# A later request for the last token matrix, and one more rounding on ScalarE

## The edit

In the steps 0 and 5 of the mixing, TensorE asked for both token matrices and both parts of z at the head of the step. It now asks for the first pair at the head, and for the second pair behind the first block of nine products. The high part of the third block of `Z3` is rounded by ScalarE and no longer by VectorE; ScalarE thus does the blocks 1 and 2, VectorE the block 0 and all three rests.

```diff
-            def z3_middle(b):
-
-                act.wait_ge(s_rank.sem, s_rank.at(b, 2))
-                a.activation(Z3[:, P:2 * P], rank_bank[1][0:3 * R, 0:P], ACT.Copy).then_inc(s_z3_mid.sem, 1)
+            def z3_later(b, kd):
+
+                act.wait_ge(s_rank.sem, s_rank.at(b, kd + 1))
+                a.activation(Z3[:, kd * P:(kd + 1) * P], rank_bank[kd][0:3 * R, 0:P], ACT.Copy)\
+                    .then_inc(s_z3_later.sem, 1)
...
                 rows_of_x(b, C - 1)
-                z3_middle(b)
+                z3_later(b, 1)
+                z3_later(b, 2)
...
                 z3_high(b, 0)
                 z3_rest(b, 0)
                 z3_rest(b, 1)
-                z3_high(b, 2)
                 z3_rest(b, 2)
...
+            def factors(b, s, j):
+
+                pe.wait_ge(s_tok_lo.sem, s_tok_lo.at(b, 2 * s + j + 1))
+                pe.wait_ge(s_z_lo.sem, s_z_lo.at(b, 2 * s + j + 1))
...
                 for j in range(2):
-                    m = 2 * s + j
-                    pe.wait_ge(s_tok_lo.sem, s_tok_lo.at(b, m + 1))
-                    pe.wait_ge(s_z_lo.sem, s_z_lo.at(b, m + 1))
                     if s in (0, C - 1):
-                        continue
+                        break
+                    factors(b, s, j)
                     mix_block(s, 0, j)
                     mix_block(s, 1, j).then_inc(s_mix.sem, 1)
...
+                factors(b, s, 0)
                 if s == 0:
                     pe.wait_ge(s_hid_sb.sem, s_hid_sb.at(b, 2 * F))
                 mix_block(s, 0, 0)
+                factors(b, s, 1)
                 mix_block(s, 0, 1).then_inc(s_mix.sem, 1)
```

More of the change, by code:

```diff
@@ L270, in token_mixer_program @@
         s_rank = sem("s_rank", KD)
-        s_z3_hi = sem("s_z3_hi", KD - 1)
-        s_z3_mid = sem("s_z3_mid", 1)
+        s_z3_hi = sem("s_z3_hi", 1)
+        s_z3_later = sem("s_z3_later", KD - 1)
         s_z3 = sem("s_z3", KD)
@@ L1197, in z3_rest @@
             def z3_rest(b, kd):
-                if kd == 1:
-                    dve.wait_ge(s_z3_mid.sem, s_z3_mid.at(b, 1))
+                if kd:
+                    dve.wait_ge(s_z3_later.sem, s_z3_later.at(b, kd))
                 else:
-                    dve.wait_ge(s_z3_hi.sem, s_z3_hi.at(b, kd // 2 + 1))
+                    dve.wait_ge(s_z3_hi.sem, s_z3_hi.at(b, 1))
                 cols = slice(kd * P, (kd + 1) * P)
```

## The program it belongs to

```python
# 1: a linear attention with a complex decay per token
S_re, S_im = (new_re + kv, new_im)          # new = a_t * S, kv = k_t v_t^T
y[:, :, t] = np.einsum('bhd,bhde->bhe', q[:, :, t], S_re)
# 2: low-rank token mixing, then an MLP
h = xt @ U @ V
u = x + h.transpose(0, 2, 1)
x = u + np.maximum(u @ w_ch1, 0.0) @ w_ch2
# 3: rotation, token mixing with two 768 x 768 matrices, channels
theta = x @ w_theta
zr, zi = x * np.cos(theta), x * np.sin(theta)
y = np.einsum('ts,bsd->btd', w_tok_r, zr) + np.einsum('ts,bsd->btd', w_tok_i, zi)
u = x + y
out = u + np.maximum(u @ w_ch, 0.0)
```

## Where the time went without the edit

| | |
|---|---|
| median of 3 runs | 758.82 us (756.59 to 760.95) |
| profiled execution | 759.31 us, span 757.5 us |
| TensorE matmul busy | 730.7 us, 96% |
| TensorE weight load busy | 713.1 us, 94% |
| VectorE busy | 499.0 us, 66% |
| ScalarE busy | 402.2 us, 53% |
| GpSimd busy | 222.9 us, 29% |
| share of the chain that ended last | PE 85%, DVE 7%, ACT 3% |
| PE idle before products, released by Z of L1204 | 0.7 us, 4 times |
| PEld idle, released by tok of L545 | 1.7 us, 4 times |

### Profiler output for the unedited kernel

One profiled execution on the slowest core, in us unless ns is written; L12 is line 12 of the kernel. 1 busy time (PEld: TensorE's weight loads), 2 busy tenths in 40 slices (PEclk: granted clock), 3 DMA queues, 4 the chain that ended last, 5 costly groups with the idle time before them and its releaser, 6 DMA issues.

```text
span 757.5 us, 13620 instructions
## 1 busy us (share of the span) xinstructions
PE 730.7 (96%) x5214; PEld 713.1 (94%) x5214; DVE 499.0 (66%) x901; ACT 402.2 (53%) x873; POOL 222.9 (29%) x176
## 2 busy tenths in 40 slices
PE   4698999999999999999999999999999999999998
PEld 4598899999999999999999999999999999999998
DVE  8797498797478578687468758697448831225544
ACT  7875557754465466664464547673454631223431
POOL 0024672624410062423420062322530010123450
PEclk9998999999999999999999999999999999999999
DMA  8685710100347830100256850010236840000121
GB/s 309 192 204 152 246 37 1 64 1 4 102 126 209 247 131 1 45 20 0 65 142 186 209 203 15 2 62 1 63 97 170 243 162 1 0 1 1 42 63 63
DMA packets 42736, 73.50 MB, mean 97 GB/s; under 512 B 8784, under 2 KB 23376, under 8 KB 42672
## 3 DMA queue, kind: packets, MB, share of 16 engines
q1 hardware_dynamic: 42384, 72.23, 32.1%
q10 hardware_dynamic: 288, 0.39, 0.3%
HBM read 48.96 MB, written 4.72 MB: 71 GB/s over the span
## 4 chain that ended last, share of the span: by engine, by line
PE 85%; DVE 7%; ACT 3%; DMA 2%; issue 2%; SPq 1%; DVEq 0%
PE bank L1320 81%; DMA region<-stream 1%; PE bank L1361 1%; PE bank L1434 1%; PE bank L1525 1%; PE bank L1393 1%; DVE logr L927 1%; DVE logr L923 1%; DVE qk_third L1058 1%; DVE stream L1072 0%; DMA stream<-in_a 0%; DVE phasor L916 0%; DVE logr L973 0%; DVE hT L1217 0%; DVE Z L1204 0%
## 5 line engine op out<-in xcount | busy, mean ns | idle before, releaser
L1320 PE MATMUL bank<-hT,w_sb 128*128 128x384 f32 x864 | 165.0, 336 | 0.0
L1320 PE MATMUL bank<-uT,w_sb 128*128 128x384 f32 x864 | 164.5, 337 | 0.0
L1320 PE MATMUL bank<-tok,z 128*128 128x384 f32 x864 | 158.7, 337 | 0.6
L1320 PEld LDWEIGHTS bank<-hT,w_sb 128*128 128x128 f32 x864 | 151.2, 188 | 0.2 <-DVE hT L1217 0.2
L1320 PEld LDWEIGHTS bank<-uT,w_sb 128*128 128x128 f32 x864 | 150.1, 188 | 1.1 <-ACT uT L766 0.5
L1320 PEld LDWEIGHTS bank<-tok,z 128*128 128x128 f32 x864 | 149.3, 188 | 1.7 <-POOL tok L545 1.7
L1217 DVE SCALAR_TENSOR_TENSOR hT<-bank,hT 128x384 fp32r<-128x384 f32 x96 | 52.7, 549 | 66.8 <-ACT hT L753 66.4
L753 ACT ACTIVATE hT<-bank 128x384 fp32r<-128x384 f32 x96 | 46.2, 482 | 73.9 <-PE bank L1320 73.8
L545 POOL TENSOR_TENSOR tok<-tok_low,tok 128x768 fp32r<-128x768 f32 x20 | 38.1, 1906 | 86.8 <-ACT tok L788 86.8
L553 POOL TENSOR_TENSOR x_sb<-uT 128x384 f32<-128x384 f32 x24 | 25.0, 1070 | 95.2 <-DVE uT L1211 62.7
L520 POOL TENSOR_TENSOR logr<-stream 128x384 f32<-128x384 f32 x18 | 15.5, 861 | 103.8 <-DMA stream<-in_a 103.8
(11 more groups left out here) (188 smaller groups left out, 1335.4 us busy)
## 6 DMA issues: line engine op xcount, KB each, us to landing
tok_low<-in_w_tok SPq DMA_DIRECT2D x20, 384.0 KB, 3.8
stream<-in_a SPq DMA_DIRECT2D x19, 384.0 KB, 5.6
stream<-in_qk SPq DMA_DIRECT2D x16, 384.0 KB, 3.9
scale<-in_w_tok SPq DMA_DIRECT2D x16, 384.0 KB, 4.2
w_raw<-in_w SPq DMA_DIRECT2D x12, 384.0 KB, 7.5
region<-qk SPq DMA_DIRECT2D x16, 256.0 KB, 3.3
region<-stream SPq DMA_DIRECT2D x15, 256.0 KB, 3.5
qk_third<-in_qk SPq DMA_DIRECT2D x8, 384.0 KB, 4.3
```

The costliest lines, as they stand in the source:

```text
L1320: return t.matmul(o, lhsT, rhs, start=start, stop=stop, is_transpose=turned)
```

## Forecast, written ahead of the run

The prediction took TensorE to bound the kernel at both changed places. It summed 758.8 - 0.56 (mixing waits) - 0.1 (Z) to about 758.1 us, range 756.3 to 759.9 us.

## On the chip

Run time stayed within half a per cent, down by 0.32%.

The kernel after takes 756.68 us (median of 21 runs, 754.49 to 759.42), the kernel before 759.47 us (21 runs, 756.25 to 762.62). The ratio is 0.9968, with a 95% interval of 0.9955 to 0.998: faster by 0.32%, that is 2.8 us in the medians and 1.5 to 3.4 us in the interval. The profiled execution of after took 758.80 us with a span of 757.1 us, at a granted clock of 0.993 as before.

What follows compares the result with a forecast made beforehand.

Steps and rivals of the forecast that it cites:

- main term: Last mixing step of each batch: a 0.14 us gap between TensorE's products closes, 4 x 0.14 = 0.56 us in all.
- the wait would vanish, with time to spare: Last mixing step: second token matrix asked for 1.57 us later, at about 740.1, long after it is ready at 738.43.
- the hole: Last batch, before the last mixing step: 0.14 us without a product, 738.55 to 738.69; same in all four batches, 0.56 us.
- Z would give almost nothing: Third block's rounding moved to ScalarE: 0 to 0.1 us a batch, taken as 0.03, 0.1 us in all.
- waits amid the products could break the stream of weight loads: Counter-case in the changed mixing steps: some 0.1 us lost at each of eight places, ending at 759.0 us; slower: 0.03.

## Afterwards

### Why the prediction was right in its direction and mis-sized its main term

The main cause of the measured gain is that the last of the six mixing steps no longer asks for its last token matrix before its first product. GpSimd finishes that matrix's rest at 738.4 us in the last batch. TensorE's weight load needed it at about 738.2 us and paused 0.43 us, in each of four batches. With the waits moved and nothing else, the last batch from the 45 products ahead of its mixing to the end went from 63.02 to 62.63 us, exactly as with the whole change. With the old waits, and the matrix made ready 1 us earlier by giving one subtraction to VectorE, it was 62.63 us too. The gain is 0.39 us a batch, 1.56 us over four batches; rounding one more block of Z on ScalarE adds 0.03 us a batch at the most.

**That the wait would vanish, with time to spare: right.** The forecast was that nine products, some 1.57 us, would stand between the request for the first and the second matrix. In the profile after, 126 products run as one piece. With GpSimd computing the last matrix's rest twice, so that it came 1.9 us later than now, the pause returned, behind the nine products, and was 0.61 us: the new order has about 1.3 us of slack.

**What the hole was worth: wrong by a factor of 2.8, the step that failed.** The forecast took the hole in the chain, from 738.55 to 738.69 us, as the whole cost: 4 x 0.14 = 0.56 us. It measured 4 x 0.39 = 1.56 us. (The forecast also took the 36 products ahead of the hole for a part of the last mixing step; they are the step before it. Nothing in its sum hangs on that.) The records of the products overlap: one lasts 0.336 us, while the next starts (21.87 - 0.336) / 125 = 0.172 us behind it. A piece of the chain thus ends 0.336 us after its last product's start, and the next product would have started 0.164 us before that end. The delay of the first product is 0.14 + 0.16 = 0.30 us. The second product behind the pause then starts 738.94 - 738.69 = 0.25 us after the first, not 0.172, which gives some 0.08 us more, and together that is 0.38 us. The timeline of the kernel before has these two starts:

```profile
738.69 0.41 PE L1320 MATMUL bank<-tok,z 128*128 128x384 f32 x1
738.94 0.85 PE L1320 MATMUL bank<-tok,z 128*128 128x384 f32 x4
```

The weight load's idle time, 0.43 us, stood in the same trace and was nearly the right price. The run with the last rest computed twice separates the two: a pause of 0.61 us in the weight loads with 0.29 us between the products cost 0.57 us.

The Trainium skill says in Perfetto Trace Analysis, section Tensor Engine Instruction (MATMUL, LD_WEIGHTS), that the end time of a TensorE record is estimated from the instruction's size, not observed. The traces here agree as far as they go: records of 0.336 us follow each other every 0.172 us, and a hole of 0.14 us between them cost 0.39 us. The section Identifying the Most-Contended Engine judges TensorE by the arithmetic that it does and by the busy share of its weight loads, and not by that of the products. The traces here agree: in the microsecond from 738 to 739 us before the change, the products were busy 0.86 and the weight loads 0.57. The 0.43 us without a weight load come near the cost of 0.39 us, the 0.14 us without a product do not.

**That Z would give almost nothing: right.** The forecast was 0 to 0.1 us a batch, taken as 0.03, since the first MLP product (`up`) waits for ScalarE's first rounding of u, which hangs on the first block of Z, and that was not touched. With Z changed alone, the stretch from the last products ahead of Z to the 45 ahead of the mixing was 75.58 us in place of 75.61, and the ratio of the times 1.0009 (0.9987 to 1.0031). With the whole change the third product of Z and V followed the other two directly, the first weight load of the first MLP product still came 1.68 us after VectorE's first rounding, as before, and the pause changed its releaser from VectorE's rest of Z (0.45 us) to ScalarE's rounding of u (0.41 us).

**That waits amid the products could break the stream of weight loads, for 0.1 us at each of eight places: it didn't happen.** With the waits for the second matrix behind the ninth product of the last step, the last two steps and the channel products, 126 in all, take 21.87 us. With all waits at the head of the step, and the last matrix ready early, the same 126 take 21.86 us.

**The sum.** Forecast were 758.1 us, a gain of 0.7 us on the 758.8 us of three runs, within a range of 756.3 to 759.9 us. The measured 756.68 us lie inside, 0.4 us above the lower end. That is no merit of the sum: the range was taken from the scatter of three runs, and the gain of 2.8 us between the medians is four times the forecast one. With the main term put right, waits and Z come to 1.56 + 0.1 = 1.7 us. The traces have 1.56 us for both together, from the 45 products ahead of the first batch's mixing to the end. The ratio's interval, 1.5 to 3.4 us, holds these figures near its edge. The other 1.1 us of the medians have no shown cause, and need none: all six profiled kernels run the same instructions up to the first Z, which begins anywhere between 88.54 and 92.73 us, and from there to the first mixing they agree within 0.04 us. What makes the opening scatter stays open.

### What to carry to other kernels

Price a stall of TensorE by the distance between two points well ahead of and behind it, in two traces. Where only one trace is at hand, the pause of the weight load in a steady stream came near the price here (0.43 us for 0.39, 0.61 us for 0.57); around Z, 1.1 us less of such pauses gave 0.1 us. The gap drawn between the products was too small by at least what one record is longer than the distance from one start to the next (0.164 us here). In a step that uses several inputs, ask for each just ahead of its first use. Moving work off an engine is worth only what the next waiter doesn't hold: follow the chain to the first product behind, and see which of its inputs the move leaves where it was.

### What the runs showed that had not been expected

Semaphore waits that are already met, put behind the ninth product of the last mixing step, cost nothing that the traces resolve: 21.87 us against 21.86 us for 126 products. And VectorE took the rest of a 128 x 768 matrix in 0.96 us, where GpSimd takes 1.84 us.
